# f_logit turned in 32x32 blocks by VectorE from the second half on, and q and k of the second half loaded ahead of three weight pieces

## The diff under test

From half 1 on, f_logit is loaded by 16 transfers instead of 3: the tile f_raw gets, in each group of 32 partitions, a run of 32 (or 16) columns of one head, so that a turn inside blocks of 32x32 puts every element in its place. ScalarE takes the sigmoid of the whole tile in place (128x1536), and VectorE turns it in 32x32 blocks into gate_T. TensorE no longer handles f_logit in these halves, and the ring has three units fewer per half. In half 0 TensorE still turns it, into banks 5 to 7. ScalarE's copy of the feed-forward's result out of PSUM (`read_x2`) moves from the end of a `both` stage to the start of the next, behind that sigmoid. The loads of q and k of half 1 are issued ahead of the weight pieces 13 to 15 and no longer behind them.

```diff
+    SQ = nc.vector.STREAM_SQUARE_SIZE
+    TB32 = HB // SQ
+    QUADS = P // SQ
+    f_blocks = f_raw[:, :, :].rearrange("p c x -> p (c x)").rearrange("p (r t x) -> p r t x", r=PAIRS, x=SQ)
+    f_blocks_v = f_logit.rearrange("b h (a t p) d -> b a h p t d", a=2, p=SQ)
+    F_LOADS = PAIRS * QUADS
...
-    for name in ("gate", "q", "k"):
+    for name in ("q", "k"):
...
+        gate_bank = bank[5:8]
...
             def load_f(b, a, n):
-                if not (isinstance(n, int) and n == 0):
-                    sp.wait_ge(unit_ready, (n - 1) * UNITS + CH)
-                load_raw(f_raw, f_v, f_loaded, b, a)
+                if isinstance(n, int) and n == 0:
+                    load_raw(f_raw, f_v, f_loaded, b, a)
+                    return
+                sp.wait_ge(gate_ready, n * CH)
+                for r in range(PAIRS):
+                    for i in range(QUADS):
+                        lo = SQ * (i % 2)
+                        width = min(SQ, D - lo)
+                        sp.dma_start(f_blocks[i * SQ:(i + 1) * SQ, r, :, 0:width],
+                                     f_blocks_v[b, a, 2 * r + i // 2, :, :, lo:lo + width]).then_inc(f_blocks_loaded, 16)
             def load_qk(b, a, n):
                 if not (isinstance(n, int) and n == 0):
-                    sp.wait_ge(unit_ready, (n - 1) * UNITS + 3 * CH)
+                    sp.wait_ge(unit_ready, (n - 1) * UNITS + 2 * CH)
...
             load_f(0, 1, 1)
-            for i in range(STAGES, STAGES + ALONE_PIECES):
+            for i in range(STAGES, STAGES + IN_ALONE):
                 load_piece(i)
             load_qk(0, 1, 1)
+            for i in range(STAGES + IN_ALONE, STAGES + ALONE_PIECES):
+                load_piece(i)
...
                 if s == "transpose" and c == "q":
-                    pool.wait_ge(read_by["act"], n * PER_HALF["act"] + CH)
+                    pool.wait_ge(gate_ready, (n + 1) * CH)
...
+                    if c == "gate" and not fine(n):
+                        act.wait_ge(f_blocks_loaded, n * 16 * F_LOADS)
+                        act.activation(f_blocks, f_blocks, ACT.Sigmoid).then_inc(gate_sigmoid, 1)
+                    if c == "gate" and fine(n):
+                        for i in range(CH):
+                            act.wait_ge(gate_turned, i + 1)
+                            act.activation(gate_T[:, :].rearrange("p (r i m) -> p r i m", r=PAIRS, i=CH)[:, :, i, :],
+                                           gate_bank[i][:, :].rearrange("p (r m) -> p r m", r=PAIRS),
+                                           ACT.Sigmoid).then_inc(gate_ready, 1)
+                    for i in range(CH if c == "q" else 0):
+                        u = i
                         act.wait_ge(unit_ready, n * UNITS + u + 1)
-                        dst = gate_T if c == "gate" else q_T
-                        act.activation(dst[:, :].rearrange("p (r i m) -> p r i m", r=PAIRS, i=CH)[:, :, i, :],
+                        act.activation(q_T[:, :].rearrange("p (r i m) -> p r i m", r=PAIRS, i=CH)[:, :, i, :],
                                        ring[u % 3][:, :].rearrange("p (r m) -> p r m", r=PAIRS),
-                                       ACT.Sigmoid if c == "gate" else ACT.Copy).then_inc(read_by["act"], 1)
...
+                step("transpose", "gate", n1, a, b)
+                if not fine(n):
+                    read_x2(n - 1)
                 for slot in range(SLOTS):
                     if slot == FT:
                         gelu_high(n, slot - 1)
                     for s in plan[slot]:
-                        step(*s, n1, a, b)
+                        if s != ("transpose", "gate"):
+                            step(*s, n1, a, b)
                     if slot < FT:
                         gelu_sigmoid(n, slot)
                     if 1 <= slot < FT:
                         gelu_high(n, slot - 1)
                     for i in slot_pieces(n, slot):
                         weight_piece(i)
-                read_x2(n)
             def moe(n):
+                read_x2(n - 1)
...
+                if s == "transpose" and c == "gate" and not fine(n):
+                    dve.wait_ge(gate_sigmoid, n)
+                    dve.wait_ge(kg_ready, ((n - 1) * LEVELS + 1) * CH)
+                    dve.wait_ge(decay_ready, (n - 1) * LEVELS + 1)
+                    dve.transpose(gate_T[:, :].rearrange("p (r t x) -> p r t x", r=PAIRS, x=SQ), f_blocks)\
+                        .then_inc(gate_ready, CH)
...
```

More of the change, by code:

```diff
@@ L216, in moe_of_attention_kernel @@
     BUILT = 3 + 2 * LEVELS
-    READER = {"transpose_gate": "act", "transpose_q": "act", "transpose_k": "dve",
+    READER = {"transpose_q": "act", "transpose_k": "dve",
               "level": "dve", "k_rows": "act", "y": "dve", "update": "dve", "x": "dve"}
@@ L254, in moe_of_attention_kernel @@
         q_loaded, k_loaded, f_loaded = ([sem(f"{n}_loaded{c}") for c in range(CH)] for n in ("q", "k", "f"))
-        v_loaded = sem("v_loaded")
+        v_loaded, f_blocks_loaded = sem("v_loaded"), sem("f_blocks_loaded")
+        gate_turned, gate_sigmoid, gate_ready = (sem(n) for n in ("gate_turned", "gate_sigmoid", "gate_ready"))
         pads_zero, pool_built, zeros_ready = sem("pads_zero"), sem("pool_built"), sem("zeros_ready")
@@ L628, in step @@
                 if s == "transpose":
[L629 to L632, removed]
+                    if c == "gate" and not fine(n):
[9 more added lines that the diff above has]
+                        u = i
                         act.wait_ge(unit_ready, n * UNITS + u + 1)
-                        dst = gate_T if c == "gate" else q_T
-                        act.activation(dst[:, :].rearrange("p (r i m) -> p r i m", r=PAIRS, i=CH)[:, :, i, :],
+                        act.activation(q_T[:, :].rearrange("p (r i m) -> p r i m", r=PAIRS, i=CH)[:, :, i, :],
                                        ring[u % 3][:, :].rearrange("p (r m) -> p r m", r=PAIRS),
-                                       ACT.Sigmoid if c == "gate" else ACT.Copy).then_inc(read_by["act"], 1)
+                                       ACT.Copy).then_inc(read_by["act"], 1)
                 if s == "level":
@@ L785, in step @@
                         for ch in range(CH):
-                            dve.wait_ge(read_by["act"], CH + ch + 1)
+                            dve.wait_ge(gate_ready, ch + 1)
+                            dve.wait_ge(read_by["act"], ch + 1)
                             part, by = (t[:, :].rearrange("p (r c m) -> p r c m", r=PAIRS, c=CH)[:, :, ch, :]
@@ L791, in step @@
                     else:
-                        dve.wait_ge(read_by["act"], n * PER_HALF["act"] + 2 * CH)
+                        dve.wait_ge(gate_ready, (n + 1) * CH)
+                        dve.wait_ge(read_by["act"], n * PER_HALF["act"] + CH)
                         dve.tensor_tensor(q_T[:, :], q_T[:, :], gate_T[:, :], ALU.mult).then_inc(qf_ready, CH)
                     for i in range(CH):
-                        u = 2 * CH + i
+                        u = CH + i
                         dve.wait_ge(unit_ready, n * UNITS + u + 1)
@@ L804, in step @@
                     if c == 0:
-                        dve.wait_ge(unit_ready, n * UNITS + 3 * CH)
+                        dve.wait_ge(unit_ready, n * UNITS + 2 * CH)
                     own = slice(c * H, (c + 1) * H)
@@ L992, in step @@
                 if s == "transpose":
-                    raw, loaded, first = {"gate": (f_raw, f_loaded, 0), "q": (q_raw, q_loaded, CH),
-                                          "k": (k_raw, k_loaded, 2 * CH)}[c]
-                    if isinstance(n, int) and n == 0 and c == "gate":
+                    if c == "gate":
+                        if not fine(n):
+                            return
                         pe.wait_ge(pads_zero, 3)
                         pe.wait_ge(pool_built, 3)
+                        for i in range(CH):
+                            pe.wait_ge(f_loaded[i], 16)
+                            for r in range(PAIRS):
+                                pair = f_raw[:, i * H + 2 * r:i * H + 2 * r + 2, :].rearrange("p j x -> p (j x)")
+                                last = pe.transpose(gate_bank[i][:, r * P:(r + 1) * P], pair, ident[:, :])
+                            last.then_inc(gate_turned, 1)
+                        return
+                    raw, loaded, first = {"q": (q_raw, q_loaded, 0), "k": (k_raw, k_loaded, CH)}[c]
                     for i in range(CH):
```

## What the kernel has to compute

```python
def _attn_ref(q, k, v, f_logit):            # (4, 8, 768, 48) each
    f = 1.0 / (1.0 + np.exp(-f_logit))
    for t in range(S):
        state = f[:, :, t, :, None] * state + np.einsum('bhd,bhe->bhde', k[:, :, t], v[:, :, t])
        y[:, :, t] = np.einsum('bhd,bhde->bhe', q[:, :, t], state)
def _moe_ref(x, w_in, w_out):               # x (3072, 384), w_in (384, 2048)
    h = x @ w_in
    return (h * (1.0 / (1.0 + np.exp(-1.702 * h)))) @ w_out
def _moe2_ref(x, domain_probs, w1, w2):     # w1 (4, 384, 1024)
    p = domain_probs / (domain_probs.sum(-1, keepdims=True) + 1e-09)
    for e in range(4):
        out += p[:, e:e + 1] * (np.maximum(x @ w1[e], 0.0) @ w2[e])
```

## The kernel as it stood

| | |
|---|---|
| median of 3 runs | 1517.1 us (1517.06 to 1517.43) |
| profiled execution | 1517.99 us, span 1516.3 us |
| granted TensorE clock (mean) | 0.997 |
| TensorE busy | 1487.6 us, 98% of the span |
| VectorE / ScalarE / GpSimd busy | 42% / 29% / 29% |
| chain that ended last | TensorE 90%, GpSimd 3%, issue 2% |
| transposes of f_logit on TensorE (96) | 14.1 us busy |
| idle of TensorE put down to loads of q and k | 2.5 us and 2.1 us |

### Its profile

How to read it: one execution, slowest core, us unless ns; L and a number is a source line. 1 busy time by engine, 2 the same in 40 slices (tenths; PEclk the granted TensorE clock), 3 DMA queues, 4 the chain that set the end, 5 groups by cost and what they waited for, 6 DMA issues and landing times.

```text
span 1516.3 us, 24000 instructions
## 1 busy us (share of the span) xinstructions
PE 1487.6 (98%) x8824; PEld 1405.9 (93%) x8824; DVE 630.8 (42%) x946; ACT 441.8 (29%) x793; POOL 435.8 (29%) x395
## 2 busy tenths in 40 slices
PE   6899999999999999999999999999999999999998
PEld 5799999999999999999999999999999999999998
DVE  8574645546374555522342332332333233232223
ACT  6352534344342534333221111111111111111111
POOL 8584545445363544535200001001000000100000
PEclk9999999999999999999999999999999999999999
DMA  8422222220302221020311001010010000100011
GB/s 153 88 69 32 49 32 48 32 48 1 64 15 32 48 32 32 1 79 1 120 42 42 0 0 42 0 42 0 0 41 0 21 20 0 41 0 0 21 41 62
DMA packets 125665, 52.91 MB, mean 35 GB/s; under 512 B 104096, under 2 KB 120992, under 8 KB 125600
## 3 DMA queue, kind: packets, MB, share of 16 engines
q1 hardware_dynamic: 125600, 51.96, 15.4%
HBM read 42.52 MB, written 9.44 MB: 34 GB/s over the span
## 4 chain that ended last, share of the span: by engine, by line
PE 90%; POOL 3%; issue 2%; DVE 1%; ACT 1%; DMA 1%; SPq 1%; POOLq 0%; DVEq 0%; ACTq 0%
PE bank L988 12%; PE bank L987 12%; PE bank L986 12%; PE bank L1173 9%; PE bank L1171 9%; PE bank L1172 9%; PE bank L1031 8%; PE bank L1118 4%; PE bank L1119 4%; PE bank L1120 4%; PE bank L1065 3%; PE bank L1075 1%; PE bank L1062 1%; POOL decays L497 1%; POOL k_T L538 1%
## 5 line engine op out<-in xcount | busy, mean ns | idle before, releaser
L755 ACT ACTIVATE h_h<-bank 128x512 fp32r<-128x512 f32 x192 | 114.8, 598 | 637.6 <-PE bank L988 637.6
L1173 PE MATMUL bank<-we_h,h_l 128*128 128x384 f32 x768 | 257.2, 335 | 0.0
L1171 PE MATMUL bank<-we_h,h_h 128*128 128x384 f32 x768 | 257.0, 335 | 0.0
L1172 PE MATMUL bank<-we_l,h_h 128*128 128x384 f32 x768 | 256.9, 334 | 0.0
L940 DVE SCALAR_TENSOR_TENSOR h_l<-bank,h_h 128x512 fp32r<-128x512 f32 x192 | 132.7, 691 | 284.3 <-ACT h_h L755 284.3
L590 POOL TENSOR_TENSOR we_l<-we_raw,we_h (+1 forms) x48 | 63.1, 1315 | 621.7 <-ACT we_h L745 621.7
L572 POOL TENSOR_TENSOR g_l<-sig,g_h 128x384 fp32r<-128x384 f32 x128 | 161.0, 1258 | 263.3 <-ACT g_h L698 263.1
L988 PE MATMUL bank<-x,we_l 128*128 (+1 forms) x576 | 225.0, 391 | 0.0
L987 PE MATMUL bank<-x,we_h 128*128 (+1 forms) x576 | 224.9, 390 | 0.0
L986 PE MATMUL bank<-x,we_h 128*128 (+1 forms) x576 | 224.0, 389 | 0.0
L951 DVE SCALAR_TENSOR_TENSOR acc<-bank,p_n,acc 128x384 f32 (+1 forms) x192 | 105.2, 610 | 266.1 <-PE bank L1173 266.1
(11 more groups left out here) (91 smaller groups left out, 2099.1 us busy)
## 6 DMA issues: line engine op xcount, KB each, us to landing
we_raw<-in_moe_w SPq DMA_DIRECT2D x16, 768.0 KB, 6.1
f_raw<-in_f_logit SPq DMA_DIRECT2D x24, 192.0 KB, 4.4
q_raw<-in_q SPq DMA_DIRECT2D x24, 192.0 KB, 4.1
k_raw<-in_k SPq DMA_DIRECT2D x24, 192.0 KB, 5.0
v_sb<-in_v SPq DMA_DIRECT2D x24, 192.0 KB, 4.5
x_dram<-work SPq DMA_DIRECT2D x8, 576.0 KB, 3.4
x_raw<-x_dram SPq DMA_DIRECT2D x12, 384.0 KB, 4.2
out_dram<-acc SPq DMA_DIRECT2D x5, 768.0 KB, 3.6
```

The costliest lines, as they stand in the source:

```text
L1171: pe.matmul(dst, hh, wh, start=j == 0, stop=False)
L1172: pe.matmul(dst, hh, wl, start=False, stop=False)
L1173: last = pe.matmul(dst, hl, wh, start=False, stop=j == GT - 1)
```

## Expected

The prediction took TensorE, 98% busy, to bound the kernel. From 1517.1 us it subtracted 8.4 for six later boundaries and 3.0 for the first, giving 1505.7 us, range 1502.8 to 1509.5.

## On the chip

Run time went down by 0.69%.

| | before | after |
|---|---|---|
| median | 1517.1 us (1516.20 to 1517.43, 4 runs) | 1506.0 us (1505.21 to 1508.79, 4 runs) |
| profiled execution | 1517.99 us, span 1516.3 us | 1505.92 us, span 1504.1 us |
| ratio after / before | | 0.9931, 95% interval 0.9914 to 0.9948 |

The change makes the kernel 11.1 us faster, and the two profiled spans lie 12.2 us apart (the profiled run of before took 0.9 us more than its median). These are the lines of the page after that answer to the table of before: engines with busy time and share of the span, and the chain that ended last.

The account below looks back on a forecast made before the run.

Parts of the forecast that it names:

- The later boundaries: Start of halves 2 to 7: TensorE saves 12 f_logit transposes, 1.41 us each time, about 8.4 us over six.
- What replaces them fits in idle time: ScalarE's whole-tile sigmoid (about 1.60 us) and VectorE's turn (2 to 3 us) fit where those engines are idle.
- gate_T being ready earlier: After VectorE's turn: gate_T is ready earlier than before and GpSimd's decays start earlier; no separate saving given.
- The way to a slower kernel: VectorE's turn takes 10 us, sig's product comes 5 us late seven times: about 1541 us; slower by over 0.2%: 0.04.
- 16 small transfers are issued long before they are needed: Loads of f_logit: the 16 small transfers are issued long before they are needed; no time given.
- The first boundary: Half 0 to half 1: q's load goes out 3.2 us earlier, k's last chunk near 67 us; about 3 us saved.
- the missing transposes give nothing of their own there: First boundary: the missing f_logit transposes are contained in the 3 us, since the feed-forward's first product still waits for x_l.

Follow-up runs that it names:

- the blocks alone: Changed kernel with the load order of before (q and k of half 1 behind weight pieces 13 to 15): 1509.36 us, ratio 0.9946.

## Review

### Why the prediction came true, and which of its terms were off

**The cause.** The kernel went from 1517.1 to 1506.0 us because TensorE, which is 98% busy and bounds it, no longer spends 12 transposes at the start of each attention half from the second on, and because q and k of the second half (half 1) arrive earlier. (In the second half it takes both: there TensorE waited for q as soon as the transposes were gone.) With the 32x32 turn alone the kernel took 1509.36 us, with the load order alone 1515.21 us, beside 1517.51 us before the change, so about 8.2 and 2.3 us. With q transposed twice in halves 1 to 7, 12 transposes put back under everything else of the change, it took 1515.8 us, and the six halves from the transposes of k in half 1 to those in half 7 took 518.5 us, against 518.3 before the change and 510.7 with it.

**The later boundaries.** The prediction counted 1.41 us for the transposes of f_logit in each of six halves, 8.4 us. Five of the six became 1.33 to 1.40 us shorter and one 0.91, 7.6 us in all; in a second profile of the changed kernel the six together were 8.0 us shorter. The mechanism was right, and the term was 0.4 to 0.8 us too large. 1.41 us is the length of the row of weight loads, and also the time from the last product before the transposes to the first behind them; without the transposes 0.17 us of that stays, and the products behind them run 0.09 us closer together, which makes 1.33. The rest is one boundary at which TensorE stood still for 0.81 us, with no cause that the profile shows, against 0.34 in the second profile. This is the mis-sized term of the sum.

**What replaces them fits in idle time.** The prediction gave ScalarE one sigmoid of the whole tile and VectorE one turn, both in time in which the engine was idle. That held. The sigmoid of the whole tile was put at 1.60 us and takes 1.48; the turn was put at 2 to 3 us and takes 1.78 in all seven halves. VectorE then still idles for 3.27 us before its next product. Doing the turn twice in halves 2 to 7 added 1.78 us of work to each and left their spacing unchanged (510.3 us for the six with it and without). So the gain doesn't come from gate_T being ready earlier either. The way to a slower kernel, a turn of 10 us, was far off. The Trainium skill, "VectorE: DVE Perf Modes", section "The three transpose paths", says that VectorE's transpose yields independently turned 32x32 blocks and not a full 128x128 one. The trace agrees in that one such instruction over 128x1536 stands in each of these halves; the full transpose is made of it and of the 16 loads, which lay the blocks out.

**The loads.** That 16 small transfers are issued long before they are needed held in the later halves: in half 3 their issue takes 9.75 us of the queue and ends near 246 us, and the sigmoid needs the tile at the next boundary, some 67 us on. The Trainium skill, "DMA: Bandwidth & Descriptors", section "Rules for kernel authors", advises to coalesce many small transfers into a large one; here the 22,959 packets more cost no time that a row shows in the later halves. In half 0 the same 16 take the queue for 11 us from 19.9 us on, ahead of weight pieces, which before the change went out from 24.1 us and now from 31.0. The prediction did not speak of that. Whether it delays half 0 was not isolated; in the profiles half 0 ended no later for it (58.17 us against 58.94).

**The first boundary.** This is the stretch from the last transpose of half 0 to the first level of half 1. The prediction gave it 3.0 us, from the load of q going out 3.2 us earlier and the last chunk of k coming near 67 us instead of 70.03. It took 17.64 us and takes 14.50, so 3.1 us less, and the last transposes of k start at 66.0 us. The load was 3.9 us earlier on the clock, of which 0.8 us is half 0 ending sooner. The prediction also said that the missing transposes give nothing of their own there, since the feed-forward's first product waits for x_l. That held nearly: with the load order alone the stretch took 14.82 us, 0.3 more than with both, and with the blocks alone 17.72. Where the transposes stood, TensorE now waits 1.27 us for x_l.

**What the sum left out.** Half 0 ended 0.8 us sooner in the profile, and the stretch behind the transposes of k in half 7 was 0.6 us shorter. Neither was forecast. The first is no gain of the change that I can claim, since it goes with TensorE's clock and differs from run to run (below). Of the second, 0.5 us lies behind TensorE's very last product, where the result is stored: from there to the end it took 3.85 us before and takes 3.32. All six profiles of kernels with the 32x32 turn have the shorter stretch (928.9 to 929.0 us from those transposes to the end), the two without it don't (929.5); its cause stays open. The predicted 1505.7 us against the measured 1506.0 is therefore closer than its terms, and in part by luck: one term too large by 0.4 to 0.8 us met one of about 0.6 that was left out.

### What to carry to other kernels

Here one engine was 98% busy and idle time on the others stood at the same place. Moving a layout step to them was worth the time of the instructions that went, and the rows of that place priced it within 0.1 us per pass (1.41 for some 1.34) where nothing else intervened. At the one place where the same engine waited for data right after the step, removing the step was worth nothing until the data came earlier: look for the load first. A gain of a few microseconds is best read from marks inside the trace, and between runs of like granted clock: eight runs of the changed kernel spread over 4.4 us, and the five at a clock of 0.999 over 0.9.

### What the runs showed of the hardware

TensorE's granted clock fell from its upper level (2.4 GHz) to its lower (1.2 GHz) for a few microseconds in the first 70 us, in every one of the eight profiles and at different places. The view of stretches (length, busy, granted clock as a share of the full one, DMA share, GB/s), before the change:

```profile
44.00:48.00 4.00, 4.00 (x21) 0.52 0.02 4
48.00:52.00 4.00, 4.00 (x26) 0.62 0.18 66
```

and of the changed kernel with q transposed twice:

```profile
24.00:28.00 4.00, 3.51 (x16) 0.57 0.58 70
...
48.00:52.00 4.00, 4.00 (x23) 0.55 0.01 4
52.00:56.00 4.00, 4.00 (x24) 0.59 0.00 0
```

Before it fell, TensorE had been busy only in part in each case, for 1.6 to 3.4 of the 4 us ahead (2.54 from 40 to 44 us before the change): in half 0 it waits for VectorE between the levels of the scan. What it costs can be read from a group of 8 products at either level, in the timeline before, at a granted clock of 0.50 and of 1.00:

```profile
46.47 1.99 PE L1075 MATMUL bank<-v_sb,k_rows 128*128 128x96 f32 x8
...
52.97 1.10 PE L1075 MATMUL bank<-v_sb,k_rows 128*128 128x96 f32 x8
```

The kernel with q twice had the most such stretches and ended half 0 at 62.78 us; the second profile of the changed kernel had one, near 24 to 28 us, and ended it at 57.96. That spread of almost 5 us is larger than the gain of the load order. Over the eight profiles the end of half 0 goes with the clock. What was missing from the full clock between 20 and 60 us, added up over the 4 us stretches, is 1.7 us in the four that ended it at 57.91 to 58.30 us (the changed kernel, twice, among them), 3.4 us in the three that ended it at 58.94 to 59.74 (the kernel before among them), and 6.8 us in the one with q twice. Five of the six profiles of kernels that load f_logit in blocks show a stretch at 24 to 28 us, and neither of the two that don't; whether the loads bring it about wasn't tried.
